# Attention scores by halves of the array's rows, a tile at one point, with the turns dealt anew

## The edit

The block-diagonal keys go; the turned keys are copied as they are into `kT`, one head of a pair in rows 0 to 63 and the other in rows 64 to 127. Each head has a matmul of its own of 64 rows and 72 columns, the even heads in the upper half of the array's rows and into one bank, the odd heads in the lower half and into another. A tile's scores stand at one point, not two; VectorE shifts the even heads' bank and then the odd heads'. After the first tiles both banks are `p_s` and `p_t`, and a tile's probabilities are turned at one point into the same two banks, so that scores wait for copied turns and turns for shifted scores. All the points are dealt anew, on every engine.

```diff
-    k_blk = mem.put("k_blk", [P, PAIRS, 2 * KEYS])
+    kT = mem.put("kT", [P, PAIRS, KEYS])
...
-            def score_bank(u):
-                return (p_s, p_h[0], p_h[1])[u % 3] if u < PARTS else p_s
+            def score_banks(i):
+                return ((p_s, p_h[0]), (p_h[1], p_t), (p_s, p_h[0]), (p_s, p_h[0]), (p_h[1], p_s))[i] if i < NT else (p_s, p_t)
...
             def probs_bank(i, half):
-                return p_y[:, 2, :] if i < 3 and half == 1 else p_t[:]
+                return p_t[:] if half == 0 else p_y[:, 2, :] if i < 3 else p_s[:]
...
-                def scores(n, t, half=0):
+                scored, probs_turned = [0], [0]
+                def scores(n, t):
                     i = n * NT + t
-                    pe.wait_ge(k_blk_ready, n + 1)
+                    pe.wait_ge(kT_ready, n + 1)
                     pe.wait_ge(qT_copied, i + 1)
-                    part = part_of(i, half)
                     if n == 0:
-                        after(pe, shifted, part - 2)
+                        after(pe, shifted, (0, 0, 2, 6, 7)[t])
                     else:
-                        pe.wait_ge(shifted, part)
-                    bank = score_bank(part)
-                    for u in range(2):
-                        if t < NT - 1:
-                            last = nc.tensor.matmul(bank[:, u * 2 * KEYS:(u + 1) * 2 * KEYS], qT[i % 2][:, 2 * half + u, :],
-                                                    k_blk[:, 2 * half + u, :], start=True, stop=True)
+                        pe.wait_ge(shifted, 2 * i)
+                        pe.wait_ge(pT_copied, probs_turned[0])
+                    scored[0] = i + 1
+                    banks = score_banks(i)
+                    half = [slice(r * HD, (r + 1) * HD) for r in range(2)]
+                    if t < NT - 1:
+                        for gg in range(PAIRS):
+                            for r in range(2):
+                                last = nc.tensor.matmul(banks[r][:, gg * KEYS:(gg + 1) * KEYS], qT[i % 2][half[r], gg, :],
+                                                        kT[half[r], gg, :], start=True, stop=True)
+                                if gg == PAIRS - 1:
+                                    last.then_inc(s_ready, 1)
...
-                def transpose_probs(n, t, half=0):
+                def transpose_probs(n, t, halves=(0, 1)):
                     i = n * NT + t
                     pe.wait_ge(probs_ready, i + 1)
...
+                        if half == 0 or i >= 3:
+                            pe.wait_ge(shifted, 4 if i < 3 else 2 * scored[0])
...
                     if t == 0:
-                        if p < 3:
-                            transpose_probs(n, (p + 1) // 2, (p + 1) % 2)
-                        if p == 0 and more:
-                            pe.wait_ge(x_lo_done, UNITS * tau)
-                            transpose_keys(m1)
+                        if p == 0:
+                            transpose_probs(n, 1)
+                            if more:
+                                pe.wait_ge(qT_copied, m1 * NT + 1)
+                                transpose_keys(m1)
                         if p == 1 and more:
-                            pe.wait_ge(k_blk_ready, m1 + 1)
-                            transpose_q(m1, 0)
+                            scores(m1, 0)
+                            transpose_q(m1, 1)
                         if p == 2 and more:
-                            scores(m1, 0, 0)
-                            transpose_q(m1, 1)
+                            pe.wait_ge(qT_copied, m1 * NT + 2)
+                            transpose_q(m1, 2)
                         if p in (3, 4):
                             if more and p == 3:
-                                pe.wait_ge(qT_copied, m1 * NT + 2)
+                                scores(m1, 1)
+                                pe.wait_ge(qT_copied, m1 * NT + 3)
                             values(tau, p - 3)
...
-                    nc.scalar.activation(k_blk[0:HD, :, 0:KEYS], view[0:HD], ACT.Copy)
-                    nc.scalar.activation(k_blk[HD:P, :, KEYS:2 * KEYS], view[HD:P], ACT.Copy).then_inc(k_blk_ready, 1)
+                    nc.scalar.activation(kT[:], p_x[:, 0:PAIRS * KEYS].rearrange("p (g j) -> p g j", j=KEYS), ACT.Copy).then_inc(kT_ready, 1)
...
-                nc.vector.memset(k_blk[:], 0.0).then_inc(zeroed, 1)
-
...
+                    elif more:
+                        if t == 0 and p in (1, 3):
+                            shift_both(m1, p // 2)
+                        if t == 1 and p in (0, 2):
+                            shift_both(m1, 2 + p // 2)
+                        if t == 2 and p == 0:
+                            shift_both(m1, 4)
                     if t < 2 and p in (3, 4):
                         low_x(tau, p - 3)
```

More of the change, by code:

```diff
@@ L612, in scores @@
-                    last.then_inc(s_ready, 1)
-                def transpose_probs(n, t, half=0):
+                        pe.wait_ge(shifted, 2 * i)
[10 more added lines that the diff above has]
+                                    last.then_inc(s_ready, 1)
+                    else:
+                        for u in range(2):
+                            for e in range(2):
+                                for r in range(2):
+                                    last = nc.tensor.matmul(banks[r][e * REST:(e + 1) * REST, u * KEYS:(u + 1) * KEYS],
+                                                            qT[i % 2][half[r], 2 * e + u, 0:REST], kT[half[r], 2 * e + u, :],
+                                                            start=True, stop=True)
+                                    if u == 1 and e == 1:
+                                        last.then_inc(s_ready, 1)
@@ L615, in transpose_probs @@
+                def transpose_probs(n, t, halves=(0, 1)):
                     i = n * NT + t
                     pe.wait_ge(probs_ready, i + 1)
[L617 to L620, removed]
+                    for half in halves if t < NT - 1 else (0,):
+                        if i > 0 and half == 0:
+                            pe.wait_ge(pT_copied, part_of(i) - (1 if i < 3 else 0))
+                        if i in (1, 2) and half == 1:
+                            pe.wait_ge(pT_copied, part_of(i))
+                        if half == 0 or i >= 3:
+                            pe.wait_ge(shifted, 4 if i < 3 else 2 * scored[0])
+                        probs_turned[0] = part_of(i, half) + 1
+                        for u in range(VH):
+                            last = nc.tensor.transpose(probs_bank(i, half)[0:KEYS, u * P:(u + 1) * P], probs[i % P_RING][:, half * VH + u, :], ident[:])
+                        last.then_inc(pT_ready, 1)
@@ L644, in opening @@
                     if p in (4, 5):
-                        transpose_probs(0, 3, p - 4)
+                        transpose_probs(0, 3, (p - 4,))
+                    if p == 6:
+                        transpose_probs(0, 4)
                     if p == 7:
@@ L648, in opening @@
                         transpose_keys(1)
[L649 to L652, removed]
                     if p == 8:
-                        pe.wait_ge(k_blk_ready, 2)
+                        scores(1, 0)
                         transpose_q(1, 1)
@@ L659, in opening @@
                     if p == 10:
+                        scores(1, 1)
                         pe.wait_ge(qT_copied, NT + 3)
                         values(2, 0)
[L662 to L665, removed]
                     if p == 12:
+                        scores(1, 2)
                         values(2, 1)
-                    if p == 14:
+                    if p == 13:
                         pe.wait_ge(x_lo_done, UNITS * 3)
                         transpose_q(1, 3)
-                    if p == 15:
-                        pe.wait_ge(qT_copied, NT + 4)
+                    if p == 14:
+                        scores(1, 3)
                         transpose_q(1, 4)
[L674 to L677, removed]
+                    if p == 16:
+                        scores(1, 4)
                     if p == 17:
-                        scores(1, 4)
+                        transpose_probs(1, 0)
                     if p == 18:
@@ L689, in opening, with third_four @@
                         pe.wait_ge(qT_copied, 2 * NT + 1)
[L690 to L693, removed]
+                        values(3, 0)
+                        scores(2, 0)
+                    if p == 21:
+                        values(3, 1)
                     if p == 22:
-                        scores(2, 0, 1)
+                        transpose_probs(1, 2)
+                    if p == 23:
                         pe.wait_ge(x_lo_done, UNITS * 4)
                         transpose_q(2, 1)
[L698 to L701, removed]
+                def third_four(p):
+                    if p == 0:
+                        scores(2, 1)
                         transpose_q(2, 2)
-                        scores(2, 1, 1)
```

(168 more changed lines are left out.)

50 lines of the change are left out of this document (16 added, 34 removed).

## The computation

```python
# q, k, v: [8, 8, 576, 64] f32; pool = 8, so 72 keys a head
k_p = k.reshape(B, H, 72, 8, D).mean(axis=3)
v_p = v.reshape(B, H, 72, 8, D).mean(axis=3)
scores = scale * np.matmul(q, k_p.transpose(0, 1, 3, 2))
scores = scores - np.max(scores, axis=-1, keepdims=True)
attn = np.exp(scores)
attn = attn / (np.sum(attn, axis=-1, keepdims=True) + 1e-09)
x = np.matmul(attn, v_p)                      # -> [4608, 512]
h = x @ w_in                                  # 512 -> 2048
x = (h * (1.0 / (1.0 + np.exp(-h)))) @ w_out  # 2048 -> 512
# then the routed experts, which the change leaves as they are
```

## Where the time went without the edit

| | |
|---|---|
| time, median of 3 runs | 1382.18 us (1378.44 to 1383.04) |
| the profiled execution | 1380.18 us, span 1378.4 us |
| TensorE matmuls busy | 1313.6 us, 95% of the span |
| VectorE, ScalarE, GpSimd busy | 52%, 36%, 17% |
| TensorE's share of the chain that ended last | 85% |
| scores (L606, L610), turned probabilities (L619), values (L635), busy | 51.7, 43.2, 42.4 us |

### One profiled run, no edit

How to read it: one execution, slowest core, us unless ns; L and a number is a source line. 1 busy time by engine, 2 the same in 40 slices (tenths; PEclk the granted TensorE clock), 3 DMA queues, 4 the chain that set the end, 5 groups by cost and what they waited for, 6 DMA issues and landing times.

```text
span 1378.4 us, 20173 instructions
## 1 busy us (share of the span) xinstructions
PE 1313.6 (95%) x6984; PEld 1132.5 (82%) x6984; DVE 717.5 (52%) x1748; ACT 499.3 (36%) x952; POOL 234.1 (17%) x214
## 2 busy tenths in 40 slices
PE   5897999999999999999999999999779999999997
PEld 4676888888888999999999999999657888888776
DVE  6844456355441227655676555775867222222843
ACT  4644455455443422222222222222456332223733
POOL 4834253232310200000000000000200000000000
PEclk9999999999999999999999999999889999999999
DMA  8726655444312581322013332121577111111821
GB/s 219 205 73 177 175 148 145 129 138 130 107 69 92 144 300 45 116 104 92 20 73 103 115 116 66 42 93 70 199 261 275 46 39 46 39 46 39 296 71 41
DMA packets 136033, 162.22 MB, mean 118 GB/s; under 512 B 45042, under 2 KB 90098, under 8 KB 135952
## 3 DMA queue, kind: packets, MB, share of 16 engines
q1 hardware_dynamic: 130112, 147.63, 34.4%
q0 software_dynamic: 5120, 12.19, 2.3%
q10 hardware_dynamic: 720, 1.35, 0.3%
HBM read 109.05 MB, written 56.98 MB: 120 GB/s over the span
## 4 chain that ended last, share of the span: by engine, by line
PE 85%; DVE 6%; DMA 2%; ACT 2%; issue 2%; POOL 1%; SPq 0%; DVEq 0%; ACTq 0%; POOLq 0%
PE p_h L767 28%; PE p_y L797 27%; PE pe_y L1732 9%; PE pe_h L1721 9%; DVE e L294 3%; PE p_x L635 2%; PE p_s L606 2%; PE p_t L619 2%; PE pe_hT L1713 2%; PE p_x L590 1%; PE pe_xT L1702 1%; DMA raw_first<-in_k 1%; DMA w_raw<-in_moe_w_out 0%; DVE total L1213 0%; ACT e L291 0%
## 5 line engine op out<-in xcount | busy, mean ns | idle before, releaser
L1229 DVE TENSOR_TENSOR g_lo<-g_full,g_hi 128x384 fp32r<-128x384 f32 x192 | 121.3, 632 | 285.3 <-ACT g_hi L1064 285.3
L767 PE MATMUL p_h<-x_hi,win_hi 128*128 128x384 f32 x768 | 264.9, 345 | 0.5 <-DVE x_lo L1224 0.5
L767 PE MATMUL p_h<-x_hi,win_lo 128*128 128x384 f32 x768 | 259.4, 338 | 0.0
L767 PE MATMUL p_h<-x_lo,win_hi 128*128 128x384 f32 x768 | 258.3, 336 | 0.0
L1062 ACT ACTIVATE g_full<-p_h 128x384 f32<-128x384 f32 x192 | 94.1, 490 | 416.7 <-PE p_h L767 416.5
L797 PE MATMUL p_y<-wout_hi,g_hi 128*128 128x512 f32 x576 | 230.9, 401 | 0.0
L797 PE MATMUL p_y<-wout_hi,g_lo 128*128 128x512 f32 x576 | 227.3, 395 | 0.0
L797 PE MATMUL p_y<-wout_lo,g_hi 128*128 128x512 f32 x576 | 226.7, 394 | 0.0
L1329 DVE CUSTOM_DVE_ANT_0 product<-rows,w_score 128x512 f32<-128x512 f32 x297 | 186.6, 685 | 0.0
L1732 PE MATMUL pe_y<-e,hT 128*128 128x512 f32 x672 | 170.1, 402 | 4.7 <-DVE hT L1813 4.7
L1721 PE MATMUL pe_h<-e,exT 128*128 128x512 f32 x672 | 169.7, 402 | 1.5 <-DVE exT L1798 1.5
(11 more groups left out here) (170 smaller groups left out, 1376.8 us busy)
## 6 DMA issues: line engine op xcount, KB each, us to landing
e_raw<-in_moe_w SPq DMA_DIRECT2D x64, 512.0 KB, 5.3
xT_hi<-x_hi SPq DMA_DIRECT2D x24, 384.0 KB, 3.6
xT_lo<-x_lo SPq DMA_DIRECT2D x24, 384.0 KB, 4.3
y_half<-y_sb SPq DMA_DIRECT2D x12, 768.0 KB, 4.8
x_hi<-xT_hi SPq DMA_DIRECT2D x12, 768.0 KB, 6.0
x_lo<-xT_lo SPq DMA_DIRECT2D x12, 768.0 KB, 7.6
rows<-y_half SPq DMA_DIRECT2D x12, 768.0 KB, 4.6
out<-rows SPq DMA_DIRECT2D x12, 768.0 KB, 3.6
```

The costliest lines, as they stand in the source:

```text
L767: last = nc.tensor.matmul(p_h[s % 2][:, 0:BT], win[pw][:, slot, ch * P:(ch + 1) * P], x[px][:, ch, cols], start=ch == 0 and i == 0, stop=c ...
L1229: nc.vector.tensor_tensor(g[s % G_RING][1][:], g_full[s % 2][:], g[s % G_RING][0][:].bitcast(F32), ALU.subtract).then_inc(g_lo_done, 1)
```

## Expected

TensorE was taken as the limit around the change, with no gap from 190 to 250 us. From 1382.2 us, 10.6 us of cheaper scores came off and 3 us of new waits went on: 1374.5 us, range 1367 to 1385.

## Timing with the edit

The kernel needs nearly the same time, 0.29% more.

The changed kernel takes 1387.18 us (median of 6 executions) against 1381.61 us for the kernel before on the same chips: ratio 1.0029, 95% interval 1.0017 to 1.0042 (the two medians alone give 1.0040): slower, by little. Its executions fall into two groups, two near 1382.5 us and four at 1387.0 to 1387.7 us; the profiled one (1387.43 us, span 1385.7) is of the second, and no profile of a quicker one was taken.

What follows compares the result with a forecast made beforehand.

Steps and rivals of the forecast that it cites:

- Two at a time they cost half: Full tile's scores on TensorE: 16 records of 72 columns, 1.0 us one after the other, take 0.5 us in overlapping pairs.
- The prediction's check: Price of a score record on TensorE, taken from the keys' turns: 0.25 us for four records of 72 columns.
- 0.7 us for a full tile: Full tile's scores on TensorE, with the loss behind them: about 0.7 us, 0.28 saved on each of 32 tiles.
- the way back to all rows: TensorE behind a visit of row halves: the stage that follows loses about 0.2 us.
- 0.2 us of gain: Last tile's scores on TensorE, before at 0.49 us for eight records: 0.2 us saved on each of 8 tiles.
- 10.6 us of gain: All scores on TensorE: 32 full tiles at 0.28 us and 8 last tiles at 0.2 us saved.
- I put 3 us of new waits against the gain: New waits from paired shifts on VectorE and from turns and scores sharing banks: 3 us in all.
- The wait that was named: VectorE: a tile's two shifts together, 1.9 us, make the low part of x for the second values about 3 us later.
- shared banks: Turns and scores use the same banks; counted among the causes of 3 us of new waits, without a size of its own.
- The strongest way to the other side: Row halves do not overlap and some 35 tiles each wait 0.2 us for a bank: about 1389 us; slower given 0.15.

## Looking back

### Why the prediction was wrong

The prediction was 1374.5 us, faster; the measurement is 1387.18 us against 1381.61, slower by 0.29% (0.17% to 0.42%). **The main cause is the row halves themselves.** With the scores alone put back to full rows and block-diagonal keys, in the new order of work, the kernel took 1377.35 us: the halves cost 9.8 us by the medians (7.5 us by the two ratios). By the profiled executions 3.5 us of that are lost in the steady part, where the trace shows how, and 7 us in the opening, the first block of tokens, where TensorE stayed at its lower clock for longer. The new order is a gain of some 4 us on balance (1377.35 against 1380.94 us of the kernel before beside it, ratio 0.9975, 0.9966 to 0.9985).

*"Two at a time they cost half."* This is the step that failed. The prediction took a full tile's scores from 0.98 to 0.7 us. The trace shows the two halves starting 0.01 us apart, so they do run together, but the pairs follow each other every 0.11 us, where a record of full rows took 0.12 us. A pair streams 72 columns and loads 128 columns of queries as weights in each half. TensorE's weight loads of the changed kernel come at the same distance:

```profile
206.33 0.19 PEld L613 LDWEIGHTS p_s<-kT,qT 64*128 64x128 f32 x1
206.34 0.19 PEld L613 LDWEIGHTS p_t<-kT,qT 64*128 64x128 f32 x1
206.44 0.19 PEld L613 LDWEIGHTS p_s<-kT,qT 64*128 64x128 f32 x1
```

With 104 columns streamed in place of 72 the pairs stayed 0.11 us apart, so the stream does not set them. The last tile loads only 64 columns of queries, and its groups of four records come 0.06 to 0.07 us apart; it alone got cheaper, 0.41 us where full rows in the same order take 0.64. Together these say that the loading of the 128 columns is the limit; a run with fewer query columns in the full tiles was not made. The Trainium skill, "TensorE: Matmul & The Clock Gate", section "LDWEIGHTS (loading the stationary operand)", says that a load goes by its columns and not by its rows, at columns / 1.2 ns: for 128 columns an estimate of 107 ns, and the spacing of 0.11 us agrees; the turned keys, 0.06 us apart with 128 weight columns, do not.

The prediction's check was the turned keys: four records of 72 columns in 0.25 us, 0.06 each, with 128 weight columns too. They are transposes, one record each, and the runs show that their price does not hold for an ordinary f32 matmul of that shape. Why a transpose is cheaper is not shown.

*"0.7 us for a full tile", with 0.2 us for the way back to all rows.* The way back was sized rightly (2.29 against 2.08 us of down-projections behind the visit), but there is a way in as well: the first piece of a visit lasts 0.26 us, 0.15 more than the others. A visit is 1.04 + 0.2 us where full rows take 0.98 us and nothing behind. The second visit of a batch runs straight into the values, which take 0.80 us there as elsewhere, and pays no way back of its own. On the last tile the prediction saw 0.2 us of gain; it went from 0.49 to 0.41 us. So the scores lost 3.5 us over the steady batches, by the lags, where the prediction summed 10.6 us of gain. The Trainium skill, "TensorEngine Tiling (Array Packing)", section "Key Properties", says that a change of tiling mode drains the engine; the 0.15 us ahead and the 0.2 us behind each visit agree.

*"I put 3 us of new waits against the gain."* About the right size, by another mechanism, which is luck. The wait that was named (a tile's two shifts at once on VectorE ahead of the low part of x) did not come. What came is 0.7 us in the last third of each of 7 batches, 5.0 us in all: the last tile's probabilities were now turned at the point where ScalarE starts a batch's exps, so ScalarE idled 2.23 us, copied 0.59 us, and had the 1.28 us table load and 2.74 us of exps ahead of the values' x. Putting x ahead of the last exps only moved the wait by one point (4.6 us at the next queries' turn). Putting that turn one point earlier, on full rows, removed it: 1372.77 us against 1377.35, with the same lead at the end of attention as at the start of the steady part. A batch still takes 0.4 us more than before the change; that is the most that shared banks, the other suspect for new waits, can cost.

*What the sum left out: the opening.* Two effects stand against each other there, and the prediction had neither. The new order ends the opening some 7 us earlier. The kernel before waits there 7.5 us for the low part of x, since ScalarE stands 7.13 us for a tile of weights with the exps behind it; with full rows in the new order ScalarE's wait is 0.65 us. The kernel before, then that one:

```profile
110.74 0.63 ACT L983 ACTIVATE win_hi<-w_raw 128x512 fp32r<-128x512 f32 x1 [7.13 <-DMA w_raw<-in_moe_w_in]
```

```profile
102.87 0.63 ACT L999 ACTIVATE win_hi<-w_raw 128x512 fp32r<-128x512 f32 x1 [0.65 <-DMA w_raw<-in_moe_w_in]
```

In the chain of waits of the kernel before, the DMA of these weights is issued behind GpSimd's summing of a later batch's values, the first half of which the new order has one chunk earlier. That points to this move as the gain; it was not tried apart.

Against that, in the profiled execution of the changed kernel TensorE works at its lower level until about 42.6 us: up-projections of 384 columns 0.32 us apart, which is 1.2 GHz, where the kernel before has 0.17 us, 2.4 GHz, from its first chunk's second up-projection on:

```profile
32.66 0.34 PE L767 MATMUL p_h<-x_lo,win_hi 128*128 128x384 f32 x1
32.83 0.34 PE L767 MATMUL p_h<-x_hi,win_lo 128*128 128x384 f32 x1
```

That costs 6.5 us by the first chunk and eats the gain. With 104 columns streamed in the scores of the first batch alone, and the tile of keys zeroed first, TensorE was at the higher level in the third tile's scores, at 19 us, and the kernel took 1381.29 us in the median, at most 1383.84 in ten executions. That the lower level is what the changed kernel's median carries is likely by this; it was seen in one profile.

*The strongest way to the other side* was put down as halves that do not overlap and a bank wait for each tile, at 1389 us. The time came close to that by luck: the halves overlap, and no wait of 0.2 us a tile is seen.

In sum, by the profiled execution: +6.5 (lower clock in the opening) - 6.7 (its new order) + 3.5 (halves) + 4.6 (exps behind the last turn) = +7.9 us at the end of attention, against 7.3 us between the two spans.

### What to carry to other kernels

Splitting the rows of TensorE for small contractions halves the stream but not the weight load: before counting on it, compare the columns loaded with the columns streamed (here 128 against 72, and nothing was gained; the last tile, with 64, gained), and add the way into and out of the mode for every visit. Where work is dealt by hand among engines, look at what stands in the in-order queue behind each moved piece: one copy in front of a table load and five exps cost 4.6 us in the steady part, more than the row halves did there (3.5 us). And read an opening by itself, with the spacing of a known matmul as the clock.

### What was not expected of the hardware

The column of the granted clock reads 1.00 for the stretch from 35 to 40 us of the changed kernel, where the up-projections are 0.32 us apart, twice their later distance; here the spacing told of the lower level and the column did not. It misses only the level ahead of the first rise: a later fall it shows. Behind its wait of 7.5 us the kernel before has its up-projections 0.32 us apart too, until 124.1 us, and there the column reads 0.56. In the same way it reads 0.66 for the kernel with 104 columns in the first batch between 20 and 25 us, where four turned probabilities last 0.86 us at 21.5 us, and 0.47 us at 26.7 us. From:to, length, matmul busy, granted clock, DMA share, GB/s, first the change, then the kernel before:

```profile
35.00:40.00 5.00, 5.00 (x25) 1.00 0.26 66
```

```profile
120.00:125.00 5.00, 5.00 (x21) 0.56 0.23 79
```

Before they part, at 17 us, the changed kernel and the one with 104 columns differ only in the columns that the first batch's score matmuls stream, in the zeroing of a small tile on VectorE, and in ScalarE's wait for it. Which of these brings the clock up was not taken apart.
